# First tile's halo as 30 rows per batch plus one strided transfer; first convolution on VectorE alone

**Profile.** How to read it: one execution, slowest core, us unless ns; L and a number is a source line. 1 busy time by engine, 2 the same in 40 slices (tenths; PEclk the granted TensorE clock), 3 DMA queues, 4 the chain that set the end, 5 groups by cost and what they waited for, 6 DMA issues and landing times.

```text
span 1407.9 us, 19738 instructions
## 1 busy us (share of the span) xinstructions
PE 1352.3 (96%) x7104; PEld 1180.4 (84%) x7104; DVE 1000.5 (71%) x1398; ACT 566.5 (40%) x942; POOL 122.6 (9%) x70
## 2 busy tenths in 40 slices
PE   0699999999999999999999999999999999999998
PEld 0588888888888888888888888888888888888887
DVE  3978777767777767776767777776776767777753
ACT  1354444434444443444443344443434443434443
POOL 2613000000000000000000000000000000000000
PEclk9999999999999999999999999999999999999999
DMA  4400111101011010101101011100101101011000
GB/s 130 181 29 12 42 38 39 39 0 67 11 39 39 21 46 11 64 15 39 39 0 67 11 39 39 39 28 11 67 11 39 39 0 67 11 39 39 12 12 12
DMA packets 14047, 52.21 MB, mean 37 GB/s; under 512 B 1497, under 2 KB 5077, under 8 KB 13777
## 3 DMA queue, kind: packets, MB, share of 16 engines
q1 hardware_dynamic: 14032, 52.02, 10.6%
HBM read 39.43 MB, written 12.58 MB: 37 GB/s over the span
## 4 chain that ended last, share of the span: by engine, by line
PE 93%; DVE 2%; DMA 2%; POOL 1%; issue 1%; ACT 1%; SPq 0%; ACTq 0%; DVEq 0%; POOLq 0%
PE up_ps L562 62%; PE y_ps L574 20%; PE y_ps L577 9%; DMA x_in<-in_x_dram 2%; PE turn_ps L539 1%; DVE h_lo L448 1%; PE turn_ps L542 0%; POOL tap_x L192 0%; POOL acc L197 0%; DVE hid L444 0%; DVE w_parts L467 0%; ACT h_hi L327 0%; ACT gen L305 0%; DVE acc L197 0%; DVE top L390 0%
## 5 line engine op out<-in xcount | busy, mean ns | idle before, releaser
L444 DVE TENSOR_TENSOR hid<-up_ps,sig 128x512 f32<-128x512 f32 x384 | 264.9, 690 | 303.3 <-PE up_ps L562 190.1
L574 PE MATMUL y_ps<-w_parts,h_hi 128*128 128x384 f32 x1536 | 462.7, 357 | 3.0 <-DVE h_lo L448 3.0
L327 ACT CAST h_hi<-hid 128x512 fp32r<-128x512 f32 x384 | 238.8, 622 | 496.4 <-DVE hid L444 496.4
L577 PE MATMUL y_ps<-w_parts,h_lo 128*128 128x192 f32 x1536 | 385.5, 251 | 0.0
L322 ACT ACTIVATE sig<-up_ps 128x512 f32<-128x512 f32 x384 | 229.7, 598 | 269.4 <-PE up_ps L562 269.4
L448 DVE TENSOR_TENSOR h_lo<-hid,h_hi 128x512 fp32r<-128x512 f32 x384 | 270.1, 703 | 72.4 <-ACT h_hi L327 69.7
L562 PE MATMUL up_ps<-a_hi,w_hi 128*128 128x512 f32 x768 | 311.5, 406 | 3.0 <-DVE a_rem L435 1.5
L577 PEld LDWEIGHTS y_ps<-w_parts,h_lo 128*128 128x128 f32 x1536 | 292.9, 191 | 13.8
L562 PE MATMUL up_ps<-a_rem,w_hi 128*128 128x512 f32 x768 | 304.4, 396 | 0.0
L574 PEld LDWEIGHTS y_ps<-w_parts,h_hi 128*128 128x128 f32 x1536 | 289.1, 188 | 17.8 <-DVE h_lo L448 3.6
L562 PE MATMUL up_ps<-a_hi,w_lo 128*128 128x512 f32 x768 | 303.3, 395 | 0.0
(11 more groups left out here) (42 smaller groups left out, 332.5 us busy)
## 6 DMA issues: line engine op xcount, KB each, us to landing
x_in<-in_x_dram SPq DMA_DIRECT2D x30, 960.0 KB
out_dram<-y SPq DMA_DIRECT2D x31, 384.0 KB, 2.4
gen<-in_weight_gen_dram SPq DMA_DIRECT2D x1, 1792.0 KB, 13.1
gen<-in_weight_gen_dram SPq DMA_DIRECT2D x1, 1568.0 KB, 9.5
w_raw<-in_moe_w_out_dram SPq DMA_DIRECT2D x1, 1152.0 KB, 15.4
x_in<-in_x_dram SPq DMA_DIRECT2D x1, 768.0 KB
x_in<-in_x_dram SPq DMA_DIRECT2D x4, 139.5 KB
x_in<-in_x_dram SPq DMA_DIRECT2D x1, 384.0 KB
```

The source lines that it names most:

```text
L327: act.copy(h_hi[k % HB][:], hid[k % 2][:]).then_inc(h_hi_done, 1)
L444: dve.tensor_tensor(hid[k % 2][:], val_ps(k)[:], sig[k % 2][:], ALU.mult).then_inc(hid_done, 1)
L574: pe.matmul(y_ps[:, b, 0:2 * D], h_hi[k % HB][:, cols], w2_parts[:, j].rearrange("p a d -> p (a d)"), start=(j == 0), stop=False, skip_gro ...
L577: mm = pe.matmul(y_ps[:, b, 0:D], h_lo[k % HB][:, cols], w2_parts[:, j, 0], start=False, stop=(j == FC - 1), skip_group_check=True)
```

**Old kernel.**

| | before |
|---|---|
| time, median of 3 | 1408.25 us |
| span of the profiled execution | 1407.9 us |
| TensorE (PE) busy | 1352.3 us, 96% |
| VectorE (DVE) busy | 1000.5 us, 71% |
| ScalarE (ACT) busy | 566.5 us, 40% |
| GpSimd (POOL) busy | 122.6 us, 9% |
| chain that ended last | PE 93%, DVE 2%, DMA 2%, POOL 1%, ACT 1%, issue 1% |
| first TensorE transpose starts | 41.30 us |

**Reference program.**

```python
# x (4, 4096, 192), weight_gen (4, 4096, 8 heads, 7 taps), all float32
w = exp(weight_gen - max over taps);  w = w / (sum over taps + 1e-9)
x_pad = zeros(6 rows) ahead of each batch's sequence, then x
attn[b, s, h, g] = sum over k of w[b, s, h, k] * x_pad[b, s + k, h, g]     # 7 taps, causal
a = attn.reshape(16384, 192)
gate = 1 / (1 + exp(-(a @ w_gate)));  val = a @ w_val                      # 192 x 1536 each
out = (gate * val) @ w_out                                                  # 1536 x 192
```

**Modification.** The halo of a first tile is loaded as the first 30 of a batch's 31 rows, four times, and one transfer of the four rows that remain, with a stride of 32 partitions. VectorE runs all of the first convolution. GpSimd takes the subtraction for the second batch of weights, then the low parts of w_gate, w_val and w_out as their loads and high parts come. The column groups in which w_gate and w_val are loaded and split, and the batches in which weight_gen is loaded and exponentiated, have other bounds, and the second pair's exponentials are made before the first tile.

```diff
--- before.py
+++ after.py
@@ -38,16 +38,15 @@
     FC = F // P
     REM = D - P
 
-    GROUPS = [(0, 2), (2, FC // 2), (FC // 2, 3 * FC // 4), (3 * FC // 4, FC)]
+    GROUPS = [(0, 2), (2, 4), (4, 8), (8, FC)]
     HB = 3
     CONV = 2 * K
-    HELP = slice(TI - 1, TI)
     SMAX = 4
 
-    BATCHES = [(0, 1), (1, PAIRS // 2), (PAIRS // 2, PAIRS)]
+    BATCHES = [(0, 1), (1, 2), (2, 9), (9, PAIRS)]
     TURN = FC - 3
     MAX_AT = 3
-    EXP_AT = (8, 10)
+    EXP_AT = {FC + 2: 2, 2 * FC - 2: 3}
     APARTS = 3
     EPS = 1e-9
     assert D == P + REM and N == 512 and PAD <= 2 * TI and FC % HB == 0
@@ -111,7 +110,7 @@
             return up_ps[(2 * k + 1) % 3]
 
         x_loaded = [sem(f"x_loaded{i}") for i in range(2)]
-        gen_first = sem("gen_first")
+        gen_first = [sem(f"gen_first{i}") for i in range(2)]
         gen_rest = [sem(f"gen_rest{i}") for i in range(2)]
         w1_loaded = [sem(f"w1_loaded{i}") for i in range(len(GROUPS))]
         w2_loaded = sem("w2_loaded")
@@ -127,7 +126,6 @@
         exp_done = sem("exp_done")
         smax_step = sem("smax_step")
         conv_step = sem("conv_step")
-        conv_help = sem("conv_help")
         turned = sem("turned")
         a_hi_done = sem("a_hi_done")
         a_lo_done = sem("a_lo_done")
@@ -144,7 +142,7 @@
         y_tail_done = sem("y_tail_done")
         stored = [sem(f"stored{i}") for i in range(2)]
 
-        HALO_DMAS = P // PER_BATCH
+        HALO_DMAS = P // PER_BATCH + 1
         FIRST_X = 16 * (1 + HALO_DMAS)
 
         def wait(eng, sem, count):
@@ -211,8 +209,10 @@
                 sp.wait_ge(halo_zero, t + 1)
                 for b in range(P // PER_BATCH):
                     p = b * PER_BATCH + 1
-                    sp.dma_start(x_in[t][p:p + PER_BATCH - 1, 0:halo * D],
-                                 x_rows[p - 1:p + PER_BATCH - 2, (SPAN - halo) * D:]).then_inc(x_loaded[t], 16)
+                    sp.dma_start(x_in[t][p:p + PER_BATCH - 2, 0:halo * D],
+                                 x_rows[p - 1:p + PER_BATCH - 3, (SPAN - halo) * D:]).then_inc(x_loaded[t], 16)
+                sp.dma_start(x_in[t][PER_BATCH - 1:P:PER_BATCH, 0:halo * D],
+                             x_rows[PER_BATCH - 2:P:PER_BATCH, (SPAN - halo) * D:]).then_inc(x_loaded[t], 16)
 
             def load_w1(c):
                 cols = slice(GROUPS[c][0] * P, GROUPS[c][1] * P)
@@ -227,23 +227,23 @@
                 sp.dma_start(gen[:, span].rearrange("p s h k -> p (s h k)"),
                              g_rows[:, span.start * H * K:span.stop * H * K]).then_inc(signal, 16)
 
-            load_gen(0, gen_first)
+            load_gen(0, gen_first[0])
             first_x(0)
+            load_gen(1, gen_first[1])
             load_w1(0)
             sp.dma_start(w2_raw[:], w_out.rearrange("(c p) d -> p c d", p=P)).then_inc(w2_loaded, 16)
             load_w1(1)
+            load_w1(2)
             first_x(1)
-            load_w1(2)
             load_w1(3)
-            load_gen(1, gen_rest[0])
-            load_gen(2, gen_rest[1])
+            load_gen(2, gen_rest[0])
+            load_gen(3, gen_rest[1])
 
             def store(pair, i):
                 sp.wait_ge(y_done, 2 * pair + i + 1)
                 sp.dma_start(out_rows[:, bass.ds((2 * pair + i) * TI * D, TI * D)],
                              y[i][:].rearrange("p i d -> p (i d)")).then_inc(stored[i], 16)
 
-            sp.wait_ge(conv_help, CONV)
             with nc.Fori(0, PAIRS - 1, engines=[sp.engine], hint_back_edge=True) as pair:
                 for i in range(2):
 
@@ -273,23 +273,29 @@
                 pool.tensor_tensor(y[i][:], y_parts[:, :, 0], y_parts[:, :, 1], ALU.add).then_inc(y_done, 1)
 
 
-            pool.wait_ge(x_loaded[0], FIRST_X)
-            pool.wait_ge(smax_step, SMAX)
-            for n in range(CONV):
-                if STEPS[n][2]:
-                    pool.wait_ge(conv_help, STEPS[n][2])
-                conv_instruction(pool, 0, n, HELP).then_inc(conv_help, 1)
-            for c, (low, past) in enumerate(GROUPS):
-                cols = slice(low * P, past * P)
+            def less(pair):
+                pool.wait_ge(top_done, pair + 1)
+                pool.tensor_tensor(gen[:, tokens(pair, pair + 1)], gen[:, tokens(pair, pair + 1)],
+                                   over_taps(top[:, tokens(pair, pair + 1)]), ALU.subtract).then_inc(less_top, 1)
+
+            def w1_parts_lo(c):
+                cols = slice(GROUPS[c][0] * P, GROUPS[c][1] * P)
                 pool.wait_ge(w1_loaded[c], 96)
                 pool.wait_ge(w1_hi_done, c + 1)
                 pool.tensor_tensor(w1_lo[:, :, :, cols], w1_raw[:, :, :, cols], w1_hi[:, :, :, cols].bitcast(F32),
                                    ALU.subtract).then_inc(w1_lo_done, 1)
-            for pair in range(1, PAIRS):
-                pool.wait_ge(top_done, pair + 1)
-                pool.tensor_tensor(gen[:, tokens(pair, pair + 1)], gen[:, tokens(pair, pair + 1)],
-                                   over_taps(top[:, tokens(pair, pair + 1)]), ALU.subtract).then_inc(less_top, 1)
-                if pair == BATCHES[2][0] + 2:
+
+            pool.wait_ge(less_top, 1)
+            less(1)
+            w1_parts_lo(0)
+            pool.wait_ge(w2_hi_done, 1)
+            pool.tensor_tensor(w2_parts[:, :, 1], w2_raw[:], w2_parts[:, :, 0].bitcast(F32),
+                               ALU.subtract).then_inc(w2_lo_done, 1)
+            for c in range(1, len(GROUPS)):
+                w1_parts_lo(c)
+            for pair in range(2, PAIRS):
+                less(pair)
+                if pair == BATCHES[3][0] + 2:
                     add_y(0, 0)
             add_y(0, 1)
             with nc.Fori(1, PAIRS - 1, engines=[pool.engine], hint_back_edge=True) as pair:
@@ -343,16 +349,17 @@
                 act.copy(w1_hi[:, :, :, cols], w1_raw[:, :, :, cols]).then_inc(w1_hi_done, 1)
 
             exp(0)
+            exp(1)
             w1_parts_hi(0)
             act.wait_ge(w2_loaded, 16)
             act.copy(w2_parts[:, :, 0], w2_raw[:]).then_inc(w2_hi_done, 1)
             w1_parts_hi(1)
+            w1_parts_hi(2)
             for half in range(2):
                 a_parts_hi(0, 0, half)
             for s in range(2):
                 sigmoid(s, s)
                 hidden_hi(s, s)
-            w1_parts_hi(2)
 
             def tiles(pair, last):
 
@@ -363,8 +370,8 @@
                     there = k < 2 * FC or not last
                     if there:
                         sigmoid(s, k)
-                    if first and k % FC == EXP_AT[k // FC % 2] and k < 2 * FC:
-                        exp(k // FC + 1)
+                    if first and k in EXP_AT:
+                        exp(EXP_AT[k])
                     if k % FC == 1:
                         copy_y(pair, k // FC - 1, 0)
                     if there:
@@ -408,7 +415,7 @@
                     wait(dve, conv_step, 2 * CONV * pair)
                     dve.tensor_tensor(taps[:], expo, over_taps(share[:]), ALU.mult).then_inc(smax_step, 1)
 
-            def conv(pair, i, n, rows=slice(0, TI)):
+            def conv(pair, i, n):
 
                 if n == 0:
 
@@ -418,7 +425,7 @@
                 if STEPS[n][2]:
 
                     dve.wait_ge(conv_step, CONV * (2 * pair + i) + STEPS[n][2])
-                conv_instruction(dve, i, n, rows).then_inc(conv_step, 1)
+                conv_instruction(dve, i, n, slice(0, TI)).then_inc(conv_step, 1)
 
             def a_parts_lo(pair, i, half):
                 done = APARTS * (2 * pair + i)
@@ -451,21 +458,20 @@
 
             for t in range(2):
                 dve.memset(x_in[t][:, 0:(PAD - TI * t) * D], 0.0).then_inc(halo_zero, 1)
-            dve.wait_ge(gen_first, 16)
+            dve.wait_ge(gen_first[0], 16)
             maximum(0)
             dve.wait_ge(top_done, 1)
             dve.tensor_tensor(gen[:, tokens(0, 1)], gen[:, tokens(0, 1)], over_taps(top[:, tokens(0, 1)]),
                               ALU.subtract).then_inc(less_top, 1)
+            dve.wait_ge(gen_first[1], 16)
+            maximum(1)
             dve.wait_ge(exp_done, 1)
             for step in range(SMAX):
                 softmax(0, step)
             for n in range(CONV):
-                conv(0, 0, n, slice(0, HELP.start))
+                conv(0, 0, n)
             for half in range(2):
                 a_parts_lo(0, 0, half)
-            dve.wait_ge(w2_hi_done, 1)
-            dve.tensor_tensor(w2_parts[:, :, 1], w2_raw[:], w2_parts[:, :, 0].bitcast(F32),
-                              ALU.subtract).then_inc(w2_lo_done, 1)
 
             def fill(pair, i, j, last):
 
@@ -477,7 +483,7 @@
                     if not (last and i == 1):
                         yield "conv", n
                 if first and MAX_AT <= j < MAX_AT + 4:
-                    low, past = BATCHES[i + 1]
+                    low, past = BATCHES[i + 2]
                     for p in range(low + 2 * (j - MAX_AT), min(low + 2 * (j - MAX_AT) + 2, past)):
```

(1 more changed line is left out.)

**Predicted.** It took TensorE's wait for the first tile, behind the slow halo and then VectorE and GpSimd taking turns, as the bound ahead of steady work. 3.5 + 0.5 + 3.5 + 1.5 = 9 us gained gave 1399 us, range 1388 to 1404.

**After the run.** The edit hardly moved the run time (-0.49%).

The changed kernel takes 1402.89 us (median of four runs, 1402.56 to 1403.3) against 1408.39 us for the kernel before beside it (1407.71 to 1410.07). The ratio is 0.9951, 95% interval 0.9939 to 0.9964: faster by half a per cent, 6.9 us by the ratio (the medians alone differ by 5.5 us). The spans of the profiled executions differ by 7.2 us.

The account below looks back on a forecast made before the run.

Parts of the forecast that it names:

- The halo: Before the first tile: 30 rows spread over many DMA engines, so the halo lands before 9 us.
- The start of the convolution: First tile: VectorE also waits for a second batch of weights and its maximum, so the convolution starts at 11 us.
- VectorE and GpSimd take turns: First convolution: VectorE's 12.4 us and GpSimd's 14.3 us alternate, ending at 37.7 instead of 41.2 us; 3.5 us gained.
- The first low part no longer waits: Start of TensorE's work: the first low part no longer waits behind the convolution; 0.5 us gained.
- GpSimd's later parts: Around 60:64 us: two parts of 1536 held VectorE up, one of 2048 is left; with the granted clock, 3.5 us gained.
- The exponential: Gap at 84:88 us: the next softmax no longer waits for an exponential, though ScalarE's table loads stay; 1.5 us gained.
- steady tiles stay as they are: Tiles in steady work: no change in their time.
- up to 14 us more: First convolution: if GpSimd's parts come too late to stand in its way, up to 14 us more goes.

**Why the prediction came out as it did.**

The prediction was 1399 us in a range of 1388 to 1404; 1402.9 us were measured, inside the range and 1.1 us from its upper end. The main cause of the outcome is the halo: with its transfers changed alone, the kernel took 1389.3 us, ratio 0.9848, and with everything but the halo changed, 1423.1 us, ratio 1.0089. The change is a gain of about 20 us (21.4 by the ratio, 18.9 by the spans) less a loss of about 13 (14.5 by the ratios, 11.7 by the spans), and the prediction forecast the difference without pricing the two.

- **The halo, right.** The prediction had 30 rows spread over many DMA engines and landed before 9 us. With the halo alone changed, it had landed at 7.6 us instead of 27.6 and the convolution started. The Trainium skill ("DMA: Bandwidth & Descriptors", "Why a DMA increments its semaphore by 16 and not by 1") has the number of engines divide the row count, and the traces agree: while the 31-row transfers ran, the mean busy share of the 16 DMA engines was 0.06 from 4 to 12 us, one engine's worth, and the chain waited 24.5 us; with 30 rows the share was 0.88 from 4 to 8 us and the wait 3.8 us. Other loads ran beside the 30 rows, so the share doesn't show that the halo itself had 15 engines.
- **The start of the convolution, right to a microsecond.** 11 us predicted, 12.04 measured, because VectorE takes the second batch's maximum first and waits 4.35 us for that batch. With the halo alone it starts at 7.62: that the first softmax now stands behind the second batch cost 4.4 us.
- **VectorE and GpSimd take turns, right.** The prediction added VectorE's 12.4 us of convolution and GpSimd's 14.3 us of low parts of the weights: 26.7 us, 25.0 measured. That the end came at 37.06 us, so near the 37.7 predicted, is in part luck: the start was 1.0 us too early, the length 1.7 us too long, of which 0.8 is VectorE's own share (0.95 us was taken for each instruction, but back to back they follow at 0.87). With GpSimd's parts held back until the convolution was over it took 11.6 us with the same loads running. So GpSimd's parts stretched it by 13.4 us. The Trainium skill ("SBUF — State Buffer", "SBUF: two separate sides") calls the port pair that the two engines share an exclusive lock, held for a whole instruction. The trace agrees: a multiplication of 0.87 us took 5.72 beside a part of 5.11.
- **The first low part no longer waits, right.** TensorE's first product started 4.5 us earlier (39.06 instead of 43.56 us), 4.1 for the transpose and 0.4 for the low part of the first weights, where 3.5 + 0.5 = 4.0 were predicted.
- **GpSimd's later parts, nearly right.** One part of 2048 columns in place of two of 1536 was to give 3.5 us. TensorE works a tile off in 12 blocks of columns, each with a sigmoid on ScalarE. From the first product to the sigmoid of block 8 the kernel before took 36.6 us (43.56 to 80.13), after the change 33.7 (39.06 to 72.71): 2.9 us. No run changed these parts alone; the stretch also lost VectorE's low part of w_out (5.8 us at 44.67, 3.4 of it waiting).
- **The exponential, the step that failed.** The prediction had the gap before the second transpose come of an exponential that the next softmax waited for; that dependence gone, it was to give 1.5 us, with "steady tiles stay as they are". Up to the second transpose 1.8 us were gained (from the sigmoid of block 8, 80.13 to 86.47 before, 72.71 to 77.26 after), but not for that reason. With the exponential moved back to block 8, and the softmax still free of it, this stretch took 6.34 us, as long as before the change. What the transpose waited for was VectorE's last piece of the convolution, which stood behind a high part that ScalarE made only after its table load and the exponential. The change had moved the exponential into the second tile, and the second and third tiles gave back 0.8 and 1.2 us, so the term is -0.2 us in place of 1.5. ScalarE's table load and exponential now stand in the second tile from 94.98 to 99.0 us, VectorE idles 2.68 us behind them, and the third transpose waits 2.4 us for the convolution, 1.4 before. The granted clock after that wait was 0.64 for 4.6 us, 1.7 us of work by estimate (0.36 of 4.6); before the change a like fall came after the second transpose. With the exponential back the two tiles took 1.9 us less, and the kernel 1401.2 us: the move gained nothing.

The measured terms add up: 4.5 + 2.9 + 1.8 - 2.0 = 7.2 us, the difference of the spans; the prediction had 9. They are stretches between events of the two traces, so they must add up; only the start and the exponential are backed by runs that changed one thing.

The rest of the change is also what spent the halo's gain. Against the kernel with the halo alone, the changed one starts its convolution 4.4 us later and runs it 11.5 us longer (25.0 instead of 13.5), 15.9 us at the first transpose (37.20 against 21.27). The first tile then takes 5.1 us less (40.1 against 45.2), with most of GpSimd's parts already done, and the next two tiles 0.9 more: 11.7 us, the difference of the spans (1400.7 against 1389.0). Moving GpSimd's parts behind the convolution brought the first transpose forward by 13.6 us, as the prediction's "up to 14 us more" for that case has it, but only 7.0 us of span were left of it (1396.6 us, ratio 0.9903): the parts then held VectorE up in the first tile, where an instruction of 0.68 us took 5.03, and TensorE was busy 0.73 of 4 us. That kernel is still slower than the one with the halo alone (1389.3 us). Which of the rest costs this, VectorE's convolution of all four tokens, the second batch before the first softmax, or the new column groups and batches, no run separates; 2.4 us of it stand at the first transpose (23.64 against 21.27).

The prediction reasoned from the convolution's end only. It never asked when TensorE would have started with the halo early and the work of VectorE and GpSimd left as it was. The run with the halo alone gives the answer: the first two transposes came 20.0 us earlier, the next two 19.0 and 18.9, and the first tile took 45.2 us as before, so no later load held it up.

**What to carry to other kernels.**

Where a change repairs one long wait and rearranges the work behind it, price the repair alone first: here the repair was worth about 20 us and the rearrangement took about 13 of them back. Two-input instructions of VectorE in SBUF and long instructions of GpSimd add up instead of overlapping, so GpSimd's long work belongs where VectorE has gaps, not beside the chain that TensorE's start hangs on. Before a gap is put down to a dependence, look at what stands in front of the late instruction on its own engine: here a long exponential held up a short cast behind it, and freeing the softmax of it left the gap as long as it was. For a slow transfer look at its row count before its bytes.

**What the runs showed of the hardware.**

- Four transfers of 31 rows of 4.6 KB held the chain for 24.5 us; from 4 to 12 us all DMA traffic together was 26 GB/s and the mean busy share of the 16 engines 0.06. As 30 rows and one strided transfer of four rows the same bytes had landed 3.8 us after the last issue. A load of 224 KB issued behind the slow transfers landed at 28.6 us, behind the fast ones at 8.9.
- VectorE and GpSimd alternated by instruction in these traces: GpSimd's parts of 2.4 to 5.1 us let through one VectorE instruction of 0.87 us each. With GpSimd's short convolution instructions beside it, VectorE and GpSimd kept a common step of 1.03 us.
- VectorE's product with one input in PSUM was not held up: 0.69 us at 53.62 us, beside a GpSimd part that ran from 53.24 to 57.88; the next multiplication, with both inputs in SBUF, at 54.23, took 4.46.
- The granted clock of TensorE fell after some of its idle stretches at the start: to 0.50 of full speed, 1.2 GHz, from 40 to 44 us with GpSimd's parts held back, after a stretch with 0.73 of 4 us busy. Waits of nearly the same length did not always do it: in the changed kernel it stayed 1.00 after a wait of 2.34 us before the second transpose (busy 2.92 of 4 us from 72 us, 2.74 of 4 from 76 us) and was 0.64 after one of 2.43 us before the third (busy 4.00 of 4 us from 116 us, 0.94 of 3.37 from 120 us).
